# Second MoE of an attention and two-MoE kernel: whose engine makes the sixth expert's low h, and when the last two experts' rows are gathered

**Profiler page.** How to read it: one execution, slowest core, us unless ns; L and a number is a source line. 1 busy time by engine, 2 the same in 40 slices (tenths; PEclk the granted TensorE clock), 3 DMA queues, 4 the chain that set the end, 5 groups by cost and what they waited for, 6 DMA issues and landing times.

```text
span 1096.9 us, 21645 instructions
## 1 busy us (share of the span) xinstructions
PE 986.5 (90%) x6814; PEld 849.6 (77%) x6815; DVE 473.6 (43%) x1503; ACT 443.1 (40%) x993; POOL 499.9 (46%) x462
## 2 busy tenths in 40 slices
PE   5999999999489999999999996348999999997897
PEld 5898899889378888878888885237778787796896
DVE  3667666676621111132111112676546555551110
ACT  5776767766232222242222232013343333443431
POOL 7454444542143222225222226046696776866751
PEclk9999999999589999999999998559999999998999
DMA  6555556552461111115111110053433343325300
GB/s 143 149 143 148 149 134 158 144 132 70 150 210 48 39 39 39 33 34 189 41 38 39 39 39 29 5 183 110 178 107 105 129 151 141 107 106 181 136 29 29
DMA packets 55698, 111.66 MB, mean 102 GB/s; under 512 B 7472, under 2 KB 23984, under 8 KB 55664
## 3 DMA queue, kind: packets, MB, share of 16 engines
q1 hardware_dynamic: 46528, 84.10, 25.7%
q0 software_dynamic: 9136, 27.12, 7.1%
HBM read 91.42 MB, written 19.78 MB: 101 GB/s over the span
## 4 chain that ended last, share of the span: by engine, by line
PE 74%; DVE 6%; issue 5%; POOL 4%; DMA 4%; DVEq 3%; ACT 3%; POOLq 1%; ACTq 0%; SPq 0%
PE ps_bank L859 5%; PE ps_bank L994 4%; PE ps_bank L1010 4%; PE ps_bank L841 4%; PE ps_bank L843 4%; PE ps_bank L842 4%; PE ps_bank L860 4%; PE ps_bank L861 4%; PE ps_bank L1012 4%; PE ps_bank L1011 4%; PE ps_bank L731 3%; PE ps_bank L996 3%; PE ps_bank L995 3%; PE ps_bank L720 3%; PE ps_bank L748 3%
## 5 line engine op out<-in xcount | busy, mean ns | idle before, releaser
L1470 DVE TENSOR_TENSOR sb_hl<-ps_bank,sb_hh 128x512 fp32r<-128x512 f32 x52 | 35.6, 685 | 226.9 <-ACT sb_hh L1123 226.9
L1053 ACT ACTIVATE sb_probs<-sb_masked,sb_neg_max 128x260 f32<-128x260 f32 (+1 forms) x192 | 94.3, 492 | 66.0 <-DVE sb_neg_max L1253 62.6
L512 POOL TENSOR_TENSOR sb_kl<-sb_k_raw,sb_kh 128x768 fp32r<-128x768 f32 x32 | 58.6, 1831 | 119.9 <-ACT sb_kh L1066 119.7
L597 POOL TENSOR_TENSOR sb_w2l<-sb_w_raw,sb_w2h 128x1024 fp32r<-128x1024 f32 x44 | 106.1, 2428 | 5.2 <-DMA sb_x_in<-x_rows,sb_gather_at 2.6
L994 PE MATMUL ps_bank<-sb_xh,sb_w1h 128*128 128x384 f32 x256 | 94.3, 368 | 0.6 <-DVE sb_xl L1526 0.6
L649 POOL TENSOR_TENSOR sb_w1l<-sb_w_raw,sb_w1h 128x1024 fp32r<-128x1024 f32 x32 | 76.1, 2401 | 39.4 <-ACT sb_w1h L1104 39.2
L1253 DVE CUSTOM_DVE_ANT_0 sb_masked<-ps_bank,sb_mask 128x260 f32<-128x260 f32 (+1 forms) x192 | 75.7, 400 | 33.4 <-PE ps_bank L720 31.1
L859 PE MATMUL ps_bank<-sb_w2h,sb_hh 128*128 128x512 f32 x208 | 86.2, 414 | 3.7
L996 PE MATMUL ps_bank<-sb_xh,sb_w1l 128*128 128x384 f32 x256 | 86.6, 338 | 0.0
L995 PE MATMUL ps_bank<-sb_xl,sb_w1h 128*128 128x384 f32 x256 | 86.6, 338 | 0.0
L841 PE MATMUL ps_bank<-sb_w1h,sb_xh 128*128 128x512 f32 x208 | 82.9, 398 | 3.5 <-DVE sb_w1l L1459 1.8
(11 more groups left out here) (305 smaller groups left out, 2523.9 us busy)
## 6 DMA issues: line engine op xcount, KB each, us to landing
sb_w_raw<-w1b SPq DMA_DIRECT2D x8, 2048.0 KB, 8.7
sb_w_raw<-w2b SPq DMA_DIRECT2D x8, 2048.0 KB, 11.1
sb_q_raw<-qT SPq DMA_DIRECT2D x64, 192.0 KB, 3.5
sb_k_raw<-kT SPq DMA_DIRECT2D x64, 192.0 KB, 3.7
sb_v<-v_tiles SPq DMA_DIRECT2D x32, 192.0 KB
x_rows<-sb_x_pair SPq DMA_DIRECT2D x16, 384.0 KB, 3.6
sb_w_raw<-w1a SPq DMA_DIRECT2D x3, 2048.0 KB, 9.1
sb_w_raw<-w2a SPq DMA_DIRECT2D x3, 2048.0 KB, 9.9
```

**Starting point.**

| what | value |
|---|---|
| time, three runs | 1098.14 us median, 1097.65 to 1098.53 |
| span of the profiled execution | 1096.9 us |
| PE busy | 986.5 us, 90% of the span |
| POOL busy | 499.9 us, 46% |
| DVE busy | 473.6 us, 43% |
| ACT busy | 443.1 us, 40% |
| PE share of the chain that ended last | 74% |

**Reference program.**

```python
# N, D, E, F = 3072, 512, 8, 1024
cap = N // E
order = np.argsort(-(x @ w_gate).flatten())
for idx in order:
    tok, e = idx // E, idx % E
    if assigned[tok] >= 0 or counts[e] >= cap:
        continue
    assigned[tok] = e
    counts[e] += 1
for e in range(E):
    mask = assigned == e
    h = np.maximum(x[mask] @ w1[e], 0.0)
    out[mask] = h @ w2[e]
```

**Modification.**

`FREE` goes from 6 to 5: VectorE instead of GpSimd makes the sixth expert's low h (index E - 3), and ScalarE no longer writes its float32 copy. VectorE's remaining slot work for experts seven and eight, which ran in one piece, is dealt out between these eight low h operations. TensorE's `rank_mine(E - 1)` moves from place 20 to 16 of the sixth expert, and `put_slots(E - 2)` from 16 to 20. The eighth expert's rows are gathered at the head of the seventh expert's GpSimd work, before its low w2, and no longer after it. ScalarE's order of copies stays as it was for each expert.

```diff
--- before.py
+++ after.py
@@ -161,7 +161,7 @@
         rows_in = sb("rows_in", [P, CT, DM])
         x32 = sb("x32", [P, DM])
         h32 = [sb(f"h32_{i}", [P, NB]) for i in range(2)]
-        FREE = E - 2
+        FREE = E - 3
         rows_out = [sb(f"rows_out{i}", [P, DM]) for i in range(2)]
         mine = sb("mine", [P, NT], BF16)
         mine_run = sb("mine_run", [P, NT], BF16)
@@ -668,8 +668,10 @@
 
             def expert(k, last):
 
+                if k == E - 2:
+                    gather(k + 1)
                 for f in range(FC):
-                    if f == FC - 2 and not last:
+                    if f == FC - 2 and k < E - 2:
                         gather(k + 1)
                     if k < FREE:
                         low_h(k, f)
@@ -971,9 +973,9 @@
 
                     if isinstance(k, int) and k == E - 3:
                         if place == DC * 4:
+                            rank_mine(E - 1)
+                        if place == DC * 5:
                             put_slots(E - 2)
-                        if place == DC * 5:
-                            rank_mine(E - 1)
                         if place == DC * FC + FC:
                             put_slots(E - 1)
 
@@ -1202,13 +1204,13 @@
                 if last:
                     copy_y(k, 0)
                     copy_y(k, 1)
-                elif k == FREE:
+                elif k == E - 2:
                     high_x(k + 1, 0)
                     high_x(k + 1, 1)
                     high_x(k + 1, 2)
                     copy_y(k, 0)
                     copy_y(k, 1)
-                elif k == FREE - 1:
+                elif k == E - 3:
                     high_x(k + 1, 0)
                     high_x(k + 1, 1)
                     copy_y(k, 0)
@@ -1679,16 +1681,27 @@
             dve.tensor_scalar(expert_ki[:, E - 1:E], filled_by[:], -1.0, float(E), ALU.mult, ALU.add
                               ).then_inc(expert_known, 1)
             dve.tensor_scalar(added[:], assigned_ps, filled_by[:], None, ALU.is_equal)
-            for s in range(4):
-                slots_beside(E - 2, s)
+            read_ranks(E - 2)
             dve.tensor_tensor(mine[:], tie_ps, added[:], ALU.add)
             dve.drain()
             run_mine()
-            for s in range(3):
-                slots_beside(E - 1, s)
+            for f in range(4):
+                low_h(E - 3, f)
+                mark_rows(f)
+            mark_tiles()
+            low_h(E - 3, 4)
+            keep_slots(E - 2)
+            low_h(E - 3, 5)
+            read_ranks(E - 1)
+            low_h(E - 3, 6)
+            mark_rows(0)
+            low_h(E - 3, 7)
+            for c in range(1, 4):
+                mark_rows(c)
+            mark_tiles()
             for i in range(CT):
                 low_x(E - 2, i)
-            slots_beside(E - 1, 3)
+            keep_slots(E - 1)
 
             for f in range(FC):
                 low_h(E - 2, f)
```

**After the run.** Change in run time: -1.2%.

The changed kernel takes 1084.95 us (median of four runs, 1084.66 to 1085.82); the kernel before took 1097.89 us beside it. The ratio is 0.9883, 95% interval 0.9870 to 0.9896: 12.9 us less, 12.8 by the ratio.

What follows compares the result with a forecast made beforehand. In the last experts TensorE was taken to bound the kernel, apart from two stops for row gathers. 1098.1 - 6.5 - 6.7 + 0.5 gave about 1085.3 us; predicted 1085.0 us, range 1082.5 to 1089.0.

Steps and rivals of the forecast that it cites:

- The two stops as the whole prize, 15 us: TensorE's waits before the seventh's and eighth's transposes, with the half clock behind each, cost about 8.3 and 6.7 us.
- The half clock as a part of the price: After each stop TensorE runs about 5.5 us at granted clock 0.50, which loses 2.5 to 2.7 us.
- GpSimd's order sets the seventh's gathers: Without the sixth's low h, the seventh's gathers start near 984.3, land about 994.4, stop 1.5 us: 6 to 7 us back.
- The eighth's gathers: Issued ahead of low w2, at about 1018 instead of 1028.96, landing some 7 us early: all 6.7 us come back.
- VectorE's dealt work: Eight low h of about 0.56 us between four row markings per expert fit; the seventh's slots stay near 983.4.
- the allowance of 0.5 us: Small waits of 0.5 us allowed for at the moved slot products.
- The sum: Whole kernel: 1098.1 - 6.5 - 6.7 + 0.5, about 1085.3 us; the prediction given was 1085.0 us.

Runs made afterwards that it cites:

- the other part alone: Changed kernel with the eighth's gathers back behind the seventh's low w2; sixth's low h on VectorE and dealt slot work remain: 1091.99 us, ratio 0.9939.

**Why the prediction was right.**

**The main cause.** The kernel became 12.9 us faster (1097.89 to 1084.95 us) because GpSimd issues the gathers of the last two experts' rows earlier, so that TensorE stands 1.55 us for them and not 5.75 + 4.07 us, and no longer runs at half clock behind two stops. The gathers go out earlier because GpSimd no longer makes the sixth expert's low h ahead of the seventh's, and makes low w2 after the eighth's. From the first h block of the sixth expert to that of the seventh it took 44.72 us before and 37.95 us after; from the seventh to the eighth 41.41 and 34.42 us; the rest is unchanged.

**The two stops as the whole prize, 15 us: right.** I had counted 5.75 + 4.07 us of standing still and 2.5 to 2.7 us of half clock behind each. Moving the eighth's gathers ahead of low w2 alone made the kernel 6.4 us faster (ratio 0.9942), the other part alone 6.7 us (0.9939), and both together 12.8 us, each figure good to about 1.8 us. In the traces the two parts took 7.00 us and 6.91 us alone, each from its own stretch, and 6.99 and 6.77 us together: two prices, independent of each other.

**The half clock as a part of the price: right, its length is not fixed.** With idle matmuls put before both waits, the rows came as late, the granted clock stayed at 1.00 (2.4 GHz) and the two stretches became 2.55 and 2.73 us shorter (the kernel 4.3 us, interval 2.9 to 5.8). So standing still made the clock fall, and not the DMA engines, which were 0.82 busy in the first wait, against 0.79 before. But its length varies. Before the eighth expert it lasted 5.6 us behind a stop of 4.07 us in the kernel before, and 2.9 us behind one of 4.00 us in the changed kernel with the eighth's gathers put back behind low w2; that stretch took 39.96 us and not 41.41, only 1.28 us more than the 38.68 us with idle matmuls. So the term was worth 1.3 us there. At the other three long stops (5.68, 9.44 and 5.62 us, all before the seventh expert) it was worth 2.45 to 2.64 us, reckoned as the stretch less the changed kernel's 37.95 us, less what the stop was longer than 1.55 us; so 2.5 to 2.7 us, as forecast, was the common size and 1.3 us the exception. What shortened it that once is open. The Trainium skill (TensorE: Matmul & The Clock Gate, "HAM oscillation — how this bites in real kernels") describes matmuls that start at the lower clock behind a wait for a DMA, at each such wait of its kernel; the traces agree, with 0.50 behind stops of 4.00 to 9.44 us and 1.00 behind 1.55 us.

**GpSimd's order sets the seventh's gathers: right.** Forecast from the 9.59 us that the four low w2 parts took in the seventh expert: start near 974.5, gathers near 984.3, landing near 994.4, a stop of 1.5 us at a clock hardly lowered. Measured: 974.73, 984.45, 994.52, 1.55 us, clock 1.00. With GpSimd given idle subtractions of the old size in the changed kernel, and VectorE still making the real low h, the stop was 5.62 us again and the stretch 44.66 us; and TensorE reached the transposes equally soon before and after, 19.8 us behind the first h block. So the gain of this part is GpSimd's time ahead of the gathers, and VectorE's quicker operation (0.56 us for GpSimd's 1.01) and ScalarE's spared copies count for nothing in it. The Trainium skill (GPSIMD Engine Reference, "Elementwise — side-by-side cycle accounting") gives an addition of two float32 tensors (N = 2048) 1.96 times VectorE's time on GpSimd. Here the ratio is 1.8 at 384 elements, but the two are not quite the same operation: VectorE reads the float32 values from the PSUM bank, GpSimd a copy.

**The eighth's gathers: right in effect, two sizes off.** They were to land 7 us before TensorE wants them; they landed at about 1017.6 and the first transpose would have had them at 1028.3, nearly 11 us early. I had given them the 10 us of before, when a 2 MB weight load ran beside them; without it they took about 6 us. Low w2 ends 13.7 us behind the seventh's first h block (1024.83 less 1011.17), 11.1 before: 2.6 us later, not 4, because the three issues take 3.5 us but low w2 no longer stands 1.27 us for ScalarE's high part. Neither is on the path.

**VectorE's dealt work: right, and the allowance of 0.5 us was not needed.** The seventh's slots were kept at 983.42 (forecast 983.4), 0.88 us before GpSimd ended low w2 at 984.30. The table of waits lists no other wait of TensorE in the last three experts. What the dealing is worth by itself was not tried: every kernel with VectorE's low h had the slot work dealt out.

**The sum.** The forecast rests on 6.5 and 6.7 us given back and 0.5 us lost. From 1098.1 us that makes 1085.4, not the 1085.3 written there, and the final 1085.0 is 0.4 us lower again without a term for it. The two stretches moved by -6.77 and -6.99 us in the traces and the medians by -12.9 us, of which the interval leaves about 1.4 us open either way. So the terms were right to a few tenths, and the hit to 0.05 us is luck.

**What to carry to other kernels.**

Where a fast engine waits for a gather, ask which work stands before its issue on the issuing engine and needs nothing of it: moving the issue ahead of 9.6 us of elementwise work cost nothing that TensorE waited for and gave 6.4 us. Before you put a gain down to the faster engine that took over the work, look whether the bounding engine reaches its wait any sooner: here it did not. Count behind each wait of TensorE the stretch at half clock too, read from PEclk, and expect it to vary (1.3 to 2.7 us here). A stop that is merely shortened can give all of the clock back: 5.75 us to 1.55 us left it at 1.00.

**What the runs showed of the hardware.**

In the changed kernel with an idle subtraction and a drain on GpSimd per block of the sixth expert, a drain took about 0.15 us between elementwise operations but 3.12 us just behind an indirect scatter and 4.08 us behind three indirect gathers. The second ended at 1003.62, and TensorE's transpose of the gathered rows began at 1003.40; so it looks as if the drain also waited for the engine's own indirect DMAs. But the first ended at 978.90, when the DMA engines had been empty since about 975.8. What a drain waits for is therefore open; the two ended 4.5 and 5.1 us behind the last indirect DMA instruction, and no run took the DMAs away. With a semaphore in place of the drain the same subtractions issued the gathers 4.5 us earlier: 15.75 us behind the first subtraction and not 20.24 us. The first drain accounts for 3.1 us of that, 0.8 us were lost just before the gathers, the rest is the short drains.

Three gathers of 128 rows of 2 KB were through about 6 us after the first was issued with no load beside them (1011.72 to about 1017.6 in the changed kernel; the three issues alone take 3.5 us). They landed 10.1 us after it with a 2 MB load issued at the same moment (1028.96 to 1039.07 before, 984.45 to 994.52 in the changed kernel), and 9.1 us after it with that load issued 1.9 us earlier (989.48 to 998.57).
